# Fused attention, token/channel mixer and gated convolution: the last half of z is finished between the gated stage's first tiles, and GpSimd makes z's low parts after the last chunk is scaled

## The chip, the cores and the metric

The kernel runs on one core of one Trainium2 chip. The metric is device time in microseconds (us) of one execution. The kernel before takes 728.95 us, the median of 3 runs (728.38 to 729.12).

## What is computed

Three stages follow one another, all in float32, for a batch of 4 sequences of 768 positions and 384 channels (8 heads of 48):

```python
# 1: linear attention with a decay
f = sigmoid(f_logit)
for t in range(S):
    state = f[:, :, t, :, None] * state + einsum('bhd,bhe->bhde', k[:, :, t], v[:, :, t])
    y[:, :, t] = einsum('bhd,bhde->bhe', q[:, :, t], state)
# 2: mixer over tokens, then over channels (x is y, heads side by side)
u = x + (relu(x.T @ w_tok1) @ w_tok2).T
z = u + relu(u @ w_ch1) @ w_ch2
# 3: gated feed-forward with a convolution of 3 taps along the sequence
h = relu(z @ w_in)
gate = sigmoid(conv3(h, conv_w))
out = (h * gate) @ w_out
```

## The kernel before

**High and low halves.** A float32 matmul is made of three matmuls in the format float32r: each operand is split into a top part (`..._hl[0]`, a copy rounded to that format) and a low part (`..._hl[1]`, the operand minus its top part), and `product` issues top x top, top x low and low x top. Nearly all of TensorE's work is recorded at line 445 for that reason. ScalarE makes the top parts, VectorE or GpSimd the low parts.

**Stages.** `mixed(b, nxt)` is the mixer of batch `b`. After `tokens(b)` it goes through `NIT` = 24 steps `n`, 12 of the first half of the positions and 12 of the second. While it runs, the slots of `SLOTS[n]` do the attention of batch `b + 1` in 6 chunks `c` of 128 positions, chunk 4 from step 12 on and chunk 5 from step 15 on. For the last batch (`B - 1`) there is no next one, and no slots. Then `gated(b)` runs for all four batches: `FF` = 8 tiles `f` a batch. `gated_in` on TensorE makes a tile's h in 18 matmuls (two halves of 9, banks 3 and 4), ScalarE copies it out through a ReLU (`gated_h`, two instructions), VectorE convolves it in three instructions (`conv_acc`), ScalarE takes the sigmoid (`gate`), VectorE multiplies (`gated_g`, writes `g_sb`), ScalarE makes the top part (`gated_hi`), VectorE the low part (`gated_lo`), and TensorE multiplies by w_out in `gated_out`: 12 matmuls that need the top part and 6 that need the low part. TensorE's order in the first batch is in(0), in(1), in(2), out(0), in(3), out(1), and so on: from tile 3 on, 36 matmuls a tile.

**z.** The mixer's result for half a sequence (`half` 0 or 1) is made in three pieces `d`. `residual` on VectorE adds to the accumulator the top part of u (first loop, counts `z_part`) and then its low part (second loop, counts `z_done`). `top_of_z` on ScalarE copies z's top part into a stage buffer (`z_high`), `low_of_z` on GpSimd makes its low part in place (`z_lows`), and `z_store` on SyncE's DMA queue stores both in DRAM. `z_load(b)` brings a whole batch of z back for the gated stage. Each batch is loaded from there, so the last half of batch 3 is not needed until batch 3's turn in the gated stage.

**Order.** Each engine runs its own instruction stream in the order of the code, and waits on semaphores: an instruction that waits holds all behind it on its engine. Only `gated_out`'s first piece in the first batch waits for `z_part`, since its banks held z's accumulators. GpSimd's stream in its loop over batches is `scale(b, c)` (two products that need the chunk's decays, line 373 and 377), `low_of_x` (line 385) of the chunk two earlier, and `low_of_z(b - 1, ...)` (line 410).

Of the kernel before, what the change touches and what calls it, by code (L numbers as in the profile page):

```python
# [20 lines left out]
F32 = mybir.dt.float32  # L21
F32R = mybir.dt.float32r
I32 = mybir.dt.int32
ALU = mybir.AluOpType
# [12 lines left out]
def build(nc, q, k, v, f_logit, q_t, k_t, f_t, v_rows, w_tok1, w_tok2, w_ch1, w_ch2, w_in, conv_w, w_out, out):  # L37
    B, H, S, D = q.shape
    DM = H * D
    NCH = S // P  # L40
    NPR = H // 2
    HP = P // 2
    HALF = S // 2
    HCH = HALF // P
    KD = DM // P
# [6 lines left out]
    NU = 2 * KD  # L52
# [10 lines left out]
    with ctx:  # L63
        def sb(name, shape, dt=F32, stack=None):
            return (stack or ctx).enter_context(nc.sbuf_tensor(name, shape, dt))

        def sem(name):
            return ctx.enter_context(nc.semaphore(name))
# [8 lines left out]
        u_hl = [sb(f"u_{x}", [P, KD, S], F32R, mixing) for x in "hl"]  # L77
        h2_hl = [[sb(f"h2_{x}{i}", [P, HALF], F32R, mixing) for i in range(2)] for x in "hl"]
        z_out = sb("z_out", [P, KD, HALF], F32, mixing)
# [96 lines left out]
        acc_done, z_part, z_done = sem("acc_done"), sem("z_part"), sem("z_done")  # L176
# [14 lines left out]
        def wait(eng, s, n):  # L191

            if not isinstance(n, int) or n > 0:
                eng.wait_ge(s, n)
# [143 lines left out]
        def _(pool):  # L338
# [28 lines left out]
            def scale(b, c):  # L367
                g = NCH * b + c
                here = 32 * (NCH // 2 * b + c // 2 + 1)
                k = k_raw[c % 2][:, :, :]  # L370
                wait(pool, k_here[c % 2], here)
                wait(pool, inverses, g + 1)
                pool.tensor_tensor(k, k, inv_p[:, :, :], ALU.mult).then_inc(k_scaled, 1)  # L373
                wait(pool, y_done, g - 1)
                wait(pool, q_here[c % 2], here)
                wait(pool, products, g + 1)
                pool.tensor_tensor(q_sc[c % 2][:, :, :], q_raw[c % 2][:, :, :], p_sb[:, :, :],
                                   ALU.mult).then_inc(q_scaled, 1)
# [3 lines left out]
            def low_of_x(b, c):  # L382
                g = NCH * b + c
                wait(pool, x_hi, g + 1)
                pool.tensor_tensor(x_hl[1][:, c, :], x_full[:, c, :], x_hl[0][:, c, :].bitcast(F32),
                                   ALU.subtract).then_inc(x_lo, 1)
# [20 lines left out]
            def low_of_z(b, half):  # L407
                for d in range(KD):
                    wait(pool, z_high, NU * b + KD * half + d + 1)
                    pool.tensor_tensor(z_low[:, d, :], z_out[:, d, :], z_top[:, d, :].bitcast(F32),  # L410
                                       ALU.subtract).then_inc(z_lows, 1)

            with pool.Fori(1, B) as b:
                for c in range(NCH):
                    scale(b, c)
                    if c > 1:
                        low_of_x(b, c - 2)
                    if c == NCH - 2:
                        low_of_z(b - 1, 0)
                low_of_x(b, NCH - 2)  # L420
                low_of_x(b, NCH - 1)
                low_of_z(b - 1, 1)
# [225 lines left out]
        def _(act):  # L648
# [69 lines left out]
            def top_of_z(b, half):  # L718
                for d in range(KD):
                    wait(act, z_done, NU * b + KD * half + d + 1)  # L720
                    act.activation(z_top[:, d, :], z_out[:, d, :], ACT.Copy).then_inc(z_high, 1)
# [42 lines left out]
            def gated_h(b, f):  # L764
                n = FF * b + f
                wait(act, g_done, n - 1)
                for half in range(2):
                    wait(act, in_ps, 2 * n + half + 1)
                    act.activation(h_sb[f % 2][:, 1 + half * HALF:1 + (half + 1) * HALF],
                                   bank[3 + half][:, 0:HALF], ACT.Relu).then_inc(h_done, 1)  # L770

            def gated(b):
                for f in range(FF):
                    n = FF * b + f
                    if n != 1:
                        gated_h(b, f)
                    if n == 0:
                        gated_h(0, 1)
                        top_of_z(B - 1, 1)
                    if f:  # L780
                        gated_hi(b, f - 1)
                    wait(act, conv_step, 3 * n + 3)
                    act.activation(gate[f % 2][:, :], conv_acc[f % 2][:, :], ACT.Sigmoid).then_inc(gates, 1)  # L783
                    if f == 0 and b:
                        outputs(b - 1)
                gated_hi(b, FF - 1)
# [18 lines left out]
            for b in range(B):  # L805
                gated(b)
# [4 lines left out]
        def _(dve):  # L811
# [132 lines left out]
            def mixed(b, nxt):  # L944
                for j in range(TK):
                    wait(dve, h1_hi, TK * b + j + 1)
                    dve.scalar_tensor_tensor(h1_hl[1][:, j, :], mix[TOK1_BANK[j]][:, 0:DM], 0.0, h1_hl[0][:, j, :].bitcast(F32),
                                             ALU.max, ALU.subtract).then_inc(h1_lo, 1)
                for i in range(NU):
                    half, d = divmod(i, KD)  # L950
                    at = slice(half * HALF, (half + 1) * HALF)
                    wait(dve, u_hi, NU * b + i + 1)
                    dve.tensor_tensor(u_hl[1][:, d, at], mix[TOK2_BANK[i]][:, 0:HALF],
                                      u_hl[0][:, d, at].bitcast(F32), ALU.subtract).then_inc(u_lo, 1)
                for n in range(NIT):
                    wait(dve, h2_hi, NIT * b + n + 1)
                    dve.scalar_tensor_tensor(h2_hl[1][n % 2][:, :], mix[3 + n % 2][:, 0:HALF], 0.0,  # L957
                                             h2_hl[0][n % 2][:, :].bitcast(F32), ALU.max, ALU.subtract).then_inc(h2_lo, 1)
                    if n == FC:
                        residual(b, 0)  # L960
                    if nxt is not None:
                        for stage_ in SLOTS[n]:
                            slot(nxt, *stage_)
                if nxt is not None:
                    settle(nxt)
                residual(b, 1)

            def residual(b, half):

                at = slice(half * HALF, (half + 1) * HALF)  # L970
                for d in range(KD):
                    wait(dve, z_kept[d], 32 * (2 * b + half))
                    wait(dve, acc_done, NU * b + KD * half + d + 1)
                    dve.tensor_tensor(z_out[:, d, :], mix[d][:, 0:HALF], u_hl[0][:, d, at].bitcast(F32),
                                      ALU.add).then_inc(z_part, 1)
                for d in range(KD):
                    wait(dve, z_part, NU * b + KD * half + d + 1)
                    dve.tensor_tensor(z_out[:, d, :], z_out[:, d, :], u_hl[1][:, d, at].bitcast(F32),
                                      ALU.add).then_inc(z_done, 1)

            for i in range(2):
                for tile, pad in ((f_raw, PAD_LOGIT), (k_raw, 0.0), (q_raw, 0.0)):
# [18 lines left out]
            def gated_lo(b, f):  # L1001
                n = FF * b + f
                wait(dve, g_hi, n + 1)
                dve.tensor_tensor(g_hl[1][f % RING][:, :], g_sb[f % 2][:, :],
                                  g_hl[0][f % RING][:, :].bitcast(F32), ALU.subtract).then_inc(g_lo, 1)

            def gated(b):
                for f in range(FF):
                    n = FF * b + f
                    if f:  # L1010
                        gated_g(b, f - 1)
                    if f == FF - 1:
                        gated_lo(b, f - 1)
                    h, acc = h_sb[f % 2], conv_acc[f % 2]
                    wait(dve, gates, n - 1)
                    wait(dve, h_done, 2 * n + 2)
                    dve.tensor_scalar(acc[:, :], h[:, 0:S], conv_sb[:, f, 0:1], None, ALU.mult).then_inc(conv_step, 1)
                    for tap in range(1, CW):
                        wait(dve, conv_step, CW * n + tap)
                        dve.scalar_tensor_tensor(acc[:, :], h[:, tap:tap + S], conv_sb[:, f, tap:tap + 1], acc[:, :],  # L1020
                                                 ALU.mult, ALU.add).then_inc(conv_step, 1)
                    if 0 < f < FF - 1:
                        gated_lo(b, f - 1)
                    if f == 0 and b:
                        outputs(b - 1)
                gated_g(b, FF - 1)
                gated_lo(b, FF - 1)
# [9 lines left out]
            for b in range(B):  # L1037
                gated(b)
# [33 lines left out]
```

## Time and profile before

| | |
|---|---|
| median of 3 runs | 728.95 us (728.38 to 729.12) |
| the profiled execution, its own time | 727.55 us |
| its span, first to last instruction | 725.8 us |
| TensorE busy | 673.0 us, 93% |
| VectorE / ScalarE / GpSimd busy | 401.8 / 223.1 / 154.6 us |

The profile is of one execution. In it PE is TensorE's matmuls, PEld its weight loads, DVE VectorE, ACT ScalarE, POOL GpSimd and SP SyncE, which issues DMAs; L721 is line 721 of the kernel before. Times of rows are counted from the start of the span. The mixer of the last batch ends at about 516 us, and the gated stage follows.

### The profile page before, as it was taken

The numbers are of one execution on the slowest core, as the hardware profiler recorded it, in microseconds if no ns is written. First come the engines' busy times: TensorE is split into PE (matmuls) and PEld (weight loads), VectorE is DVE, ScalarE is ACT, GpSimd is POOL, SyncE is SP. The second block draws the span as 40 slices with busy tenths as digits, with TensorE's granted clock in tenths as the row PEclk, the third lists the DMA queues.
The fourth block names the chain that finished last, engine by engine and source line by source line (L and its number), as shares of the span: only waits on it lengthen the run. The fifth ranks groups of instructions, "written<-read, shape, count | busy, mean of one in ns | idle before, by whom it ended". The sixth has DMA issues, their size and how long they took to land.

```text
span 725.8 us, 13281 instructions
## 1 busy us (share of the span) xinstructions
PE 673.0 (93%) x5120; PEld 650.8 (90%) x5120; DVE 401.8 (55%) x698; ACT 223.1 (31%) x418; POOL 154.6 (21%) x135
## 2 busy tenths in 40 slices
PE   2765799999999999989999999999989999999996
PEld 1654699999999999989998999999989999999996
DVE  5897154583345565135457232131496777776874
ACT  1442122322222232122223222121244443543542
POOL 2555313132211324012115122425100000000000
PEclk9955799999999999999999999999999999999999
DMA  4675211230142121051222026311100403200101
GB/s 120 215 177 149 38 33 46 66 99 2 38 127 61 49 68 55 2 156 33 67 66 77 2 94 232 133 54 55 39 28 14 183 1 115 82 1 1 65 1 65
DMA packets 51026, 52.82 MB, mean 73 GB/s; under 512 B 4272, under 2 KB 46512, under 8 KB 50960
## 3 DMA queue, kind: packets, MB, share of 16 engines
q1 hardware_dynamic: 50048, 48.78, 22.2%
q0 software_dynamic: 912, 3.16, 1.4%
q8 instruction: 42, 0.69, 0.4%
q14 instruction: 24, 0.20, 0.1%
HBM read 37.76 MB, written 14.16 MB: 72 GB/s over the span
## 4 chain that ended last, share of the span: by engine, by line
PE 83%; DVE 8%; issue 3%; DMA 2%; ACT 2%; POOL 2%; DVEq 0%; SPq 0%; POOLq 0%; ACTq 0%
PE bank L445 72%; PE bank L472 3%; PE bank L494 3%; PE bank L501 1%; DVE p_sb L832 1%; PE bank L483 1%; PE bank L461 1%; PE bank L530 1%; DMA stage<-in_moe_w_ch 1%; DVE attn L858 1%; DVE state L878 1%; DMA v_nat<-in_v_rows 1%; DVE w_ch_l L883 1%; DVE conv_acc L1020 1%; DVE inv_p L839 1%
## 5 line engine op out<-in xcount | busy, mean ns | idle before, releaser
L957 DVE SCALAR_TENSOR_TENSOR h_l<-bank,h_h 128x384 fp32r<-128x384 f32 x96 | 53.1, 556 | 164.0 <-ACT h_h L741 163.9
L741 ACT ACTIVATE h_h<-bank 128x384 fp32r<-128x384 f32 x96 | 47.2, 491 | 239.4 <-PE bank L445 239.4
L445 PE MATMUL bank<-h_h,w_ch_h 128*128 128x384 f32 x288 | 100.7, 350 | 0.0
L445 PE MATMUL bank<-h_h,w_ch_l 128*128 128x384 f32 x288 | 96.6, 336 | 0.0
L445 PE MATMUL bank<-u_h,w_ch_l 128*128 128x384 f32 x288 | 96.3, 335 | 0.0
L445 PE MATMUL bank<-u_h,w_ch_h 128*128 128x384 f32 x288 | 96.2, 334 | 0.0
L445 PE MATMUL bank<-u_l,w_ch_h 128*128 128x384 f32 x288 | 96.2, 334 | 0.0
L373 POOL TENSOR_TENSOR k_raw<-k_raw,inv_p 128x512 f32<-128x512 f32 x24 | 30.9, 1286 | 220.3 <-DVE inv_p L839 220.3
L445 PE MATMUL bank<-w_out_h,g_h 128*128 128x384 f32 x192 | 64.4, 335 | 3.2 <-ACT g_h L802 3.2
L1020 DVE SCALAR_TENSOR_TENSOR conv_acc<-h_sb,conv_sb,conv_acc 128x768 f32<-128x768 f32 x64 | 65.2, 1019 | 2.3
L445 PE MATMUL bank<-h_l,w_ch_h 128*128 128x384 f32 x288 | 65.4, 334 | 0.0
L445 PE MATMUL bank<-w_out_l,g_h 128*128 128x384 f32 x192 | 64.2, 334 | 0.0
L445 PE MATMUL bank<-z_h,w_in_l 128*128 128x384 f32 x192 | 64.1, 334 | 0.0
L445 PE MATMUL bank<-z_h,w_in_h 128*128 128x384 f32 x192 | 64.1, 334 | 0.0
L445 PE MATMUL bank<-z_l,w_in_h 128*128 128x384 f32 x192 | 64.1, 334 | 0.0
L445 PEld LDWEIGHTS bank<-h_h,w_ch_h 128*128 128x128 f32 x288 | 54.0, 187 | 4.2
L445 PEld LDWEIGHTS bank<-h_h,w_ch_l 128*128 128x128 f32 x288 | 54.1, 188 | 0.0
L445 PEld LDWEIGHTS bank<-u_l,w_ch_h 128*128 128x128 f32 x288 | 54.1, 188 | 0.0
L445 PEld LDWEIGHTS bank<-u_h,w_ch_l 128*128 128x128 f32 x288 | 54.1, 188 | 0.0
L445 PEld LDWEIGHTS bank<-u_h,w_ch_h 128*128 128x128 f32 x288 | 54.1, 188 | 0.0
L445 PEld LDWEIGHTS bank<-h_l,w_ch_h 128*128 128x128 f32 x288 | 51.5, 188 | 0.0
L783 ACT ACTIVATE gate<-conv_acc 128x768 f32<-128x768 f32 x32 | 27.1, 847 | 72.3 <-DVE conv_acc L1020 72.3
(110 smaller groups left out, 1222.3 us busy)
## 6 DMA issues: line engine op xcount, KB each, us to landing
f_raw<-in_f_t SPq DMA_DIRECT2D x48, 96.0 KB, 2.7
k_raw<-in_k_t SPq DMA_DIRECT2D x48, 96.0 KB, 2.4
q_raw<-in_q_t SPq DMA_DIRECT2D x48, 96.0 KB, 2.6
v_nat<-in_v_rows SPq DMA_DIRECT2D x24, 192.0 KB, 2.8
stage<-in_moe_w_ch SPq DMA_DIRECT2D x6, 768.0 KB, 4.7
z_scratch_h<-stage SPq DMA_DIRECT2D x24, 192.0 KB, 1.9
z_scratch_l<-z_out SPq DMA_DIRECT2D x24, 192.0 KB, 1.9
z_h<-z_scratch_h SPq DMA_DIRECT2D x4, 1152.0 KB, 6.0
```

The costliest lines, as they stand in the source:

```text
L373: pool.tensor_tensor(k, k, inv_p[:, :, :], ALU.mult).then_inc(k_scaled, 1)
L445: mm = pe.matmul(dst, stationary(a), moving(c), start=start and n == 0, stop=stop and n == len(parts_) - 1, **kw)
L461: mm = pe.transpose(kt_bank(b)[:, p * P:(p + 1) * P], k_raw[c % 2][:, p, :], ident[:, :])
L472: mm = pe.matmul(dst[:, p * P:(p + 1) * P], k_raw[c % 2][rows, p, :], q_sc[c % 2][rows, p, :], start=True, stop=True)
L483: mm = pe.matmul(kv_bank(b, c)[rows, i * D:(i + 1) * D], k_row[:, p, rows], v_nat[c % 2][:, i * D:(i + 1) * D], start=True, stop=True)
L494: mm = pe.matmul(dst[rows, i * D:(i + 1) * D], attn[i % 2][:, i // 2, rows], v_nat[c % 2][:, i * D:(i + 1) * D], start=i == 0, stop=c == 0 ...
L501: mm = pe.matmul(dst[rows, p * 2 * D:(p + 1) * 2 * D], q_sc[c % 2][:, p, rows], state[:, p, :], start=False, stop=True, skip_group_check=True)
L530: pe.matmul(dst[:, c * P:(c + 1) * P], x_full[:, half * HCH + c, d * P:(d + 1) * P], ident[:, :], start=c == 0, stop=False, is_transpose=T ...
L741: act.activation(h2_hl[0][n % 2][:, :], mix[3 + n % 2][:, 0:HALF], ACT.Relu).then_inc(h2_hi, 1)
L783: act.activation(gate[f % 2][:, :], conv_acc[f % 2][:, :], ACT.Sigmoid).then_inc(gates, 1)
L957: dve.scalar_tensor_tensor(h2_hl[1][n % 2][:, :], mix[3 + n % 2][:, 0:HALF], 0.0, h2_hl[0][n % 2][:, :].bitcast(F32), ALU.max, ALU.subtrac ...
L1020: dve.scalar_tensor_tensor(acc[:, :], h[:, tap:tap + S], conv_sb[:, f, tap:tap + 1], acc[:, :], ALU.mult, ALU.add).then_inc(conv_step, 1)
```

## The change

VectorE leaves the second loop of `residual` for the last half of the last batch out of its old place, and does one of its three pieces in each of the gated tiles 1, 2 and 3 of the first batch. ScalarE makes the three top parts of that half behind the gate of tile 4 of the first batch, not ahead of the gate of tile 0; GpSimd's low parts and the stores of that half wait for these. Apart from that, GpSimd makes the first half's low parts of the batch before (`low_of_z(b - 1, 0)`) after chunk 5's `scale`, not after chunk 4's, in each of the three turns of its loop.

```diff
@@ gpsimd, loop over b @@
                     scale(b, c)
                     if c > 1:
                         low_of_x(b, c - 2)
-                    if c == NCH - 2:
-                        low_of_z(b - 1, 0)
+                low_of_z(b - 1, 0)
                 low_of_x(b, NCH - 2)
                 low_of_x(b, NCH - 1)
                 low_of_z(b - 1, 1)
@@ scalar, gated @@
                     if n == 0:
                         gated_h(0, 1)
-                        top_of_z(B - 1, 1)
                     if f:
                         gated_hi(b, f - 1)
                     wait(act, conv_step, 3 * n + 3)
                     act.activation(gate[f % 2][:, :], conv_acc[f % 2][:, :], ACT.Sigmoid).then_inc(gates, 1)
+                    if n == KD + 1:
+                        top_of_z(B - 1, 1)
@@ vector, mixed @@
                 if nxt is not None:
                     settle(nxt)
-                residual(b, 1)
+                    residual(b, 1)
+                else:
+                    residual_top(b, 1)
+
+            def residual_low(b, half, d):
+                at = slice(half * HALF, (half + 1) * HALF)
+                wait(dve, z_part, NU * b + KD * half + d + 1)
+                dve.tensor_tensor(z_out[:, d, :], z_out[:, d, :], u_hl[1][:, d, at].bitcast(F32),
+                                  ALU.add).then_inc(z_done, 1)
@@ vector, gated @@
                     if 0 < f < FF - 1:
                         gated_lo(b, f - 1)
+                    if b == 0 and 0 < f <= KD:
+                        residual_low(B - 1, 1, f - 1)
```

`residual_top` is the first loop of `residual`, unchanged. ScalarE's stream at the start of the gated stage, before, reads as follows (h_sb are the four halves of tiles 0 and 1, stage<-z_out the three top parts of z):

```order
L741 ACTIVATE h_h<-bank 128x384 x9
L769 ACTIVATE h_sb<-bank 128x384 x4
L721 ACTIVATE stage<-z_out 128x384 x3
L783 ACTIVATE gate<-conv_acc 128x768
L802 ACTIVATE g_h<-g_sb 128x768
```

And ScalarE's stream at the same place in the changed kernel, where line 740 is the old 741, 768 the old 769 and 781 the old 783:

```order
L740 ACTIVATE h_h<-bank 128x384 x9
L768 ACTIVATE h_sb<-bank 128x384 x4
L781 ACTIVATE gate<-conv_acc 128x768
L802 ACTIVATE g_h<-g_sb 128x768
L781 ACTIVATE gate<-conv_acc 128x768
```

The three copies are no longer between the halves of tile 1 and the gate of tile 0. ScalarE's stream at tiles 4 and 5 of the changed kernel (line 720 is the old 721):

```order
L768 ACTIVATE h_sb<-bank 128x384 x2
L802 ACTIVATE g_h<-g_sb 128x768
L781 ACTIVATE gate<-conv_acc 128x768
L720 ACTIVATE stage<-z_out 128x384 x3
L768 ACTIVATE h_sb<-bank 128x384 x2
```

The first row is tile 4's h and the last one tile 5's: the copies stand between tile 4's gate and tile 5's h.

VectorE's stream from the end of the mixer on, in the changed kernel (975 and 981 are the old 974 and 978, 1025, 1028, 1006 and 1012 the old 1017, 1020, 998 and 1004):

```order
L957 SCALAR_TENSOR_TENSOR h_l<-bank,h_h 128x384 x11
L975 TENSOR_TENSOR z_out<-bank,u_h 128x384 x3
L1025 TENSOR_SCALAR conv_acc<-h_sb,conv_sb 128x768
L1028 SCALAR_TENSOR_TENSOR conv_acc<-h_sb,conv_sb,conv_acc 128x768 x2
L1006 TENSOR_TENSOR g_sb<-h_sb,gate 128x768
L1025 TENSOR_SCALAR conv_acc<-h_sb,conv_sb 128x768
L1028 SCALAR_TENSOR_TENSOR conv_acc<-h_sb,conv_sb,conv_acc 128x768 x2
L1012 TENSOR_TENSOR g_l<-g_sb,g_h 128x768
L981 TENSOR_TENSOR z_out<-z_out,u_l 128x384
L1006 TENSOR_TENSOR g_sb<-h_sb,gate 128x768
L1025 TENSOR_SCALAR conv_acc<-h_sb,conv_sb 128x768
```

Before, three instructions of the old line 978 stood right behind the three of 974, and none behind a g_l; now one stands behind each of the first three g_l.

GpSimd's stream within its loop, as a difference (k_raw and q_sc are `scale`, x_l `low_of_x`, z_out `low_of_z`):

```order
 L385 TENSOR_TENSOR x_l<-x_full,x_h 128x384
+L194 REGISTER_ALU
+L373 TENSOR_TENSOR k_raw<-k_raw,inv_p 128x512
+L377 TENSOR_TENSOR q_sc<-q_raw,p_sb 128x512
+L385 TENSOR_TENSOR x_l<-x_full,x_h 128x384
 L194 ISA
 L410 TENSOR_TENSOR z_out<-z_out,stage 128x384
```

Chunk 5's two products and the low part of x of chunk 3 now stand ahead of the three low parts of z, and these ahead of the low parts of x of chunks 4 and 5. TensorE's matmuls and the DMA queue's issues keep their order.

## Rows read from the trace of the kernel before

**Rows 1.** The page's first part: busy us (share of the span) and instructions.

```profile
PE 673.0 (93%) x5120; PEld 650.8 (90%) x5120; DVE 401.8 (55%) x698; ACT 223.1 (31%) x418; POOL 154.6 (21%) x135
```

**Rows 2.** Stretches, PE, PEld, DVE, ACT, POOL busy, granted clock, DMA share, GB/s.

```profile
516.00:531.00 15.00, 12.37 (x70) 11.73 (x69) 11.42 (x15) 6.11 (x12) 3.66 (x3) 1.00 0.22 79
531.00:709.00 178.00, 178.00 (x1029) 178.00 (x1028) 134.32 (x155) 77.41 (x125) 0.00 (x0) 1.00 0.13 47
```

**Rows 3.** Timeline of PE: start, us, what, [idle before it <- releaser].

```profile
525.22 0.34 PE L445 MATMUL bank<-z_h,w_in_l 128*128 128x384 f32 x1
527.19 0.44 PE L445 MATMUL bank<-w_out_h,g_h 128*128 128x384 f32 x1 [1.63 <-ACT g_h L802]
...
529.23 0.34 PE L445 MATMUL bank<-w_out_l,g_h 128*128 128x384 f32 x1
530.56 1.32 PE L445 MATMUL bank<-w_out_h,g_l 128*128 128x384 f32 x6 [0.99 <-DVE g_l L1004]
```

**Rows 4.** Timeline of ACT in the same stretch.

```profile
522.47 0.49 ACT L769 ACTIVATE h_sb<-bank 128x384 f32<-128x384 f32 x1 [1.07 <-PE bank L445]
522.86 1.34 ACT L721 ACTIVATE stage<-z_out 128x384 fp32r<-128x384 f32 x3
524.10 0.83 ACT L783 ACTIVATE gate<-conv_acc 128x768 f32<-128x768 f32 x1
526.29 0.84 ACT L802 ACTIVATE g_h<-g_sb 128x768 fp32r<-128x768 f32 x1 [1.36 <-DVE g_sb L998]
```

**Rows 5.** Timeline of DVE in the same stretch.

```profile
517.36 1.49 DVE L978 TENSOR_TENSOR z_out<-z_out,u_l 128x384 f32<-128x384 f32 x3
...
520.63 2.07 DVE L1020 SCALAR_TENSOR_TENSOR conv_acc<-h_sb,conv_sb,conv_acc 128x768 f32<-128x768 f32 x2
524.96 1.29 DVE L998 TENSOR_TENSOR g_sb<-h_sb,gate 128x768 f32<-128x768 f32 x1 [2.26 <-ACT gate L783]
526.18 1.35 DVE L1017 TENSOR_SCALAR conv_acc<-h_sb,conv_sb 128x768 f32<-128x768 f32 x1
527.57 2.08 DVE L1020 SCALAR_TENSOR_TENSOR conv_acc<-h_sb,conv_sb,conv_acc 128x768 f32<-128x768 f32 x2
529.56 0.95 DVE L1004 TENSOR_TENSOR g_l<-g_sb,g_h 128x768 fp32r<-128x768 f32 x1
```

**Rows 6.** Timeline of POOL in the same stretch.

```profile
523.45 3.66 POOL L410 TENSOR_TENSOR z_out<-z_out,stage 128x384 fp32r<-128x384 f32 x3 [18.74 <-ACT stage L721]
```

**Rows 7.** Lines 998 and 1017 from 531 to 600: ns min/median/max.

```profile
L998 DVE TENSOR_TENSOR g_sb<-h_sb,gate x12: 949/960/960, 530.6 to 595.5; 128x768 f32<-128x768 f32 x12
L1017 DVE TENSOR_SCALAR conv_acc<-h_sb,conv_sb x12: 614/620/622, 531.4 to 598.0; 128x768 f32<-128x768 f32 x12
```

**Rows 8.** Timeline of POOL in the first turn of its loop.

```profile
156.59 1.12 POOL L385 TENSOR_TENSOR x_l<-x_full,x_h 128x384 fp32r<-128x384 f32 x1
157.66 3.04 POOL L410 TENSOR_TENSOR z_out<-z_out,stage 128x384 fp32r<-128x384 f32 x3
164.27 1.29 POOL L373 TENSOR_TENSOR k_raw<-k_raw,inv_p 128x512 f32<-128x512 f32 x1 [3.56 <-DVE inv_p L839]
...
166.76 1.00 POOL L385 TENSOR_TENSOR x_l<-x_full,x_h 128x384 fp32r<-128x384 f32 x1
```

**Rows 9.** Timeline of DVE beside it.

```profile
155.74 2.18 DVE L878 TENSOR_TENSOR state<-state,carry 48x192 f32<-48x192 f32 x2
...
169.39 0.72 DVE L878 TENSOR_TENSOR state<-state,carry 48x192 f32<-48x192 f32 x2
172.43 0.56 DVE L957 SCALAR_TENSOR_TENSOR h_l<-bank,h_h 128x384 fp32r<-128x384 f32 x1 [2.32 <-ACT h_h L741]
```

**Rows 10.** Who waited for whom, PE: us in total, times, longest.

```profile
PE bank L461 <- DVE state L878: 2.2, 3, 0.8
```

**Rows 11.** Timeline of ACT: the first half of tile 5's h.

```profile
546.02 0.49 ACT L769 ACTIVATE h_sb<-bank 128x384 f32<-128x384 f32 x1 [0.53 <-PE bank L445]
```

**Rows 12.** Timeline of the SP queue: the load of batch 2's z.

```profile
560.15 0.39 SPq L315 DMA_DIRECT2D z_h<-z_scratch_h  x1
```

More of the change, by code:

```diff
@@ L965, in mixed, with residual_top @@
                     settle(nxt)
-                residual(b, 1)
-            def residual(b, half):
+                    residual(b, 1)
+                else:
+                    residual_top(b, 1)
+            def residual_top(b, half):
                 at = slice(half * HALF, (half + 1) * HALF)
@@ L975, in residual @@
                                       ALU.add).then_inc(z_part, 1)
+            def residual_low(b, half, d):
[3 more added lines that the diff above has]
+                                  ALU.add).then_inc(z_done, 1)
+            def residual(b, half):
+                residual_top(b, half)
                 for d in range(KD):
-                    wait(dve, z_part, NU * b + KD * half + d + 1)
-                    dve.tensor_tensor(z_out[:, d, :], z_out[:, d, :], u_hl[1][:, d, at].bitcast(F32),
-                                      ALU.add).then_inc(z_done, 1)
+                    residual_low(b, half, d)
             for i in range(2):
```

## The prediction

> **What bounds the kernel now.** I read the page's first part, and see that TensorE is busy for 673.0 of 725.8 us [rows 1]. What is not TensorE's work can end the kernel earlier only where it makes TensorE wait. So I read busy time by stretch next: from 531 to 709 us TensorE is busy for 178.00 of 178.00 us, but in the first 15 us of the gated stage only for 12.37 [rows 2]. The change touches just this hole, and the hole is followed by 178 us without slack, so what is won there comes out at the end unshortened, and the kernel's tail hangs on TensorE's last tile as before.
>
> TensorE's timeline shows the hole in two pieces: 1.63 us idle before the first product with w_out, ended by ScalarE's g_h, and 0.99 us before the six products with the low part, ended by VectorE's g_l [rows 3]. Their causes are in the other engines' timelines. ScalarE finishes tile 1's h at 522.47 + 0.49 = 522.96, then does z's three copies from 522.86, and starts the gate of tile 0 only at 524.10 [rows 4]; what that gate waits for on VectorE, the convolution, ended at 520.63 + 2.07 = 522.70 [rows 5]. VectorE then stood idle for 2.26 us until the gate was there, and went through g_sb, the three instructions of tile 1's convolution, and g_l without a pause [rows 5]. Two of these five were slow: g_sb took 1.29 us and the first convolution instruction 1.35 us [rows 5], against medians of 0.960 and 0.620 in the next twelve tiles [rows 7]. In just that time GpSimd makes z's low parts, from 523.45 to 527.11 [rows 6]; after it GpSimd does nothing in that stage [rows 2].
>
> **The change, part by part.**
>
> *ScalarE's copies leave.* The gate of tile 0 can start when the last h is through and the convolution is done. The copies started at 522.86, right behind that h, and 522.70 is earlier, so I let the gate start at 522.86: 524.10 - 522.86 = 1.24 us earlier [rows 4, 5].
>
> *GpSimd's low parts leave with them*, since they wait for the copies. g_sb goes from 1.29 to 0.96 us, a gain of 0.33, and the first convolution instruction from 1.35 to 0.62, a gain of 0.73 [rows 5, 7]. The two behind it (2.08) and g_l (0.95) stay.
>
> *What TensorE makes of it.* g_h comes earlier by 1.24 + 0.33 = 1.57 us, so the first product with w_out starts at 527.19 - 1.57 = 525.62 [rows 3]. The product before it starts at 525.22, and products follow one another by about 0.18 us ((529.23 - 527.19) / 11), so 0.2 us of waiting are left and the 1.57 count. The twelve top products take 12 x 0.18 = 2.2 us and end their turn at 527.8. g_l comes 1.24 + 0.33 + 0.73 = 2.30 us earlier, so the six low products start at 530.56 - 2.30 = 528.26 [rows 3, 5]. That is later than 527.8: VectorE's chain still decides, and a wait of about 0.4 us stays. The gain at this place is all of 2.30 us.
>
> *VectorE's three low additions leave the old place.* They took 1.49 us ahead of tile 0's convolution [rows 5]. No gain: that convolution waits for tile 0's h, and the gate's start above is bound by tile 1's h, which TensorE sets.
>
> *They come back in tiles 1 to 3*, one each, 0.55 us at most (1.49 / 3 is 0.50) [rows 5]. In these tiles TensorE needs 36 products, 36 x 178.00 / 1029 = 6.2 us [rows 2]; VectorE needs 0.62 + 2.08 + 0.95 + 0.96 + 0.55 = 5.2 us [rows 5, 7], so it gains on TensorE by 1 us a tile. Tightest is tile 1. The first addition starts behind g_l, at about 528.2, and delays tile 1's g_sb to 528.7; it ends at 529.7 and its g_h at 530.5, while TensorE, from 528.26 on, has 6 + 18 products to do and wants it at 528.26 + 24 x 0.173 = 532.4. Tile 1's g_l follows at 529.7 + 0.6 + 2.1 + 0.9 = 533.3 and is wanted twelve products later, at 534.5. The smallest margin is 1.2 us, more than twice the addition. Price: nothing; the cover is TensorE's product time, and were it gone, each addition would cost 0.5.
>
> *ScalarE's copies behind tile 4's gate.* Behind them waits tile 5's h, before which ScalarE was idle for 0.53 us [rows 11]. Copies of 1.34 us push its first half back by 1.34 - 0.53 = 0.8 us. The second half comes from TensorE nine products (1.6 us) later and is on time, and VectorE's convolution waits for both halves. TensorE wants the bank of the first half only a whole tile (6.2 us) after it began to fill it, over 3 us on. Price: nothing.
>
> *GpSimd's low parts in tile 5* run beside VectorE again and cost it up to 0.33 + 0.73 = 1.06 us once. It has 6.2 - 4.6 = 1.6 us to spare in a tile by then (4.6 without the addition). Price: nothing.
>
> *The stores.* SyncE's queue issues z's last six stores in order, ahead of the load of batch 2's z, at 560.15 [rows 12]. Tile 5's first h will be ready at 546.02 - 2.30 = 543.7, so the copies run at about 543.2 to 544.5 and the low parts to about 547.5 [rows 6, 11]; batch 2's load will be due at 560.15 - 2.30 = 557.9. 10 us remain. Batch 3's z is loaded later still.
>
> *The move in GpSimd's loop*, three times. Chunk 5's `scale` gains nothing: before it GpSimd stood idle for 3.56 us, waiting for VectorE's inv_p, with z's low parts long done [rows 8]. The low parts will now start behind the x_l that ends at 166.76 + 1.00 = 167.8 and run to 170.8 [rows 8]. There VectorE updates the state at 169.39, twice in 0.72 us together. The same pair took 2.18 us at 155.74, when GpSimd was at its x_l (156.59) and, before that, at the end of `scale` [rows 8, 9]. So 2.18 - 0.72 = 1.46 us are added to VectorE, which ends at 171.6 and has its next instruction at 172.43 [rows 9]. TensorE wants this state only with the last chunk's output. Price: nothing.
>
> The rule that speaks against this part is in the Trainium skill, SBUF — State Buffer, "Who interferes with whom": a VectorE instruction with two SBUF inputs and a GpSimd one that reads SBUF exclude each other for a whole instruction, whoever starts first. By that rule each of the two updates would wait for at most one low part of about 1.0 us, 2.0 us instead of 1.46, and end at 172.1, still ahead of 172.43; the sum would be the same. The trace agrees with it as far as it goes (1.09 us instead of 0.36 for each update).
>
> **Sum.** -1.24 - 0.33 - 0.73 = -2.30 us. Against the profiled execution's own 727.55 us (its span of 725.8 and 1.75 around it) that gives 725.25. That execution is 1.40 us below the median of the runs shown, 728.95, so for the median I predict 728.95 - 2.30 = 726.65, 0.32% less.
>
> The bounds: if only the copies matter, -1.24. If all idle time of the hole goes, 1.63 + 0.99 = -2.62 [rows 3].
>
> **Rivals.**
>
> *Half of it.* VectorE's two slow instructions may not be GpSimd's doing: g_sb is also the first instruction after a wait. Against it: the slow ones are just those within GpSimd's 3.66 us. Then only 1.24 comes: 727.7.
>
> *It doesn't do what it says.* Another wait ends at the same moment, and TensorE starts no earlier: g_h also needs nothing else by the code, but the product with w_out waits for three further semaphores, and the instruction streams of two engines are laid out anew. For it speaks only that a wait is put down to one releaser. 728.95.
>
> *More.* TensorE waits 2.2 us in total, three times, for a state update that runs beside GpSimd [rows 10]. If z's low parts, which start at 157.66 while that update still runs (155.74 + 2.18 = 157.92) [rows 8, 9], hold it up, their move gives back up to these 2.2 us: 724.45. Against it: the overlap is only 0.26 us, and the instructions that run beside nearly all of it are not z's.
>
> *Slower.* z's low parts in their new place meet the state update of chunk 4. It decides only if the delay reaches what TensorE waits for: beyond 0.8 us (172.43 - 171.6) it pushes VectorE's next h_l. If the 1.46 us were paid in full in each of three turns, the change would cost 4.38 - 2.30 = +2.1: 731.0. Against it: the margin above, and that h_l itself is not wanted before a whole block of products.
>
> **How the numbers follow.** The forecast has a chance of 0.72, half of it 0.09, nothing 0.09, more 0.05, slower 0.05. Medians of three scatter by some tenths (the runs shown span 0.74 us), so the forecast's own range is 725.9 to 727.4; the range reaches from 725.7, a little beyond all idle time gone, to 728.2, which takes in half of it. That leaves out 0.19. A measurement of this kernel can tell about 0.2% from no change, 1.46 us: below 727.49 is faster. The forecast is there but for 0.02 of its chance, "more" too, and a third of "half": 0.77. No measurable change: 0.16. Slower: 0.07.
>
> **What would show it.** In the changed kernel's profile: the gate of tile 0 directly behind tile 1's h; g_sb near 0.96 and the first convolution instruction near 0.62 us there; TensorE's waits at this place 0.1 to 0.3 and 0.4 us in place of 1.63 and 0.99; no new wait of TensorE in tiles 1 to 6; the state update of chunk 4 slow, near 1.1 us each, without a wait behind it. A wait of TensorE for g_l or h_sb in tiles 1 to 6, or one for VectorE's h_l near 172 us, would make the prediction wrong.

## The result and the profile after

The changed kernel takes 727.27 us in the median of 22 runs, the kernel before 729.34 in as many runs beside it: 2.07 us less, a ratio of 0.997 with a 95% interval of 0.996 to 0.998. The forecast was 2.30 less. Single runs scatter more than the three of before showed: 725.69 to 730.08 for the changed kernel and 728.22 to 731.57 for the one before.

The profiled execution takes 727.15 us with a span of 725.4, only 0.4 below that of before. So the place itself has to be compared, not the two spans. TensorE's timeline of the changed kernel, from the first product of the gated stage to the first low product of tile 0:

```profile
517.95 0.33 PE L444 MATMUL bank<-z_h,w_in_h 128*128 128x384 f32 x1
...
527.13 0.34 PE L444 MATMUL bank<-z_h,w_in_l 128*128 128x384 f32 x1
527.54 0.45 PE L444 MATMUL bank<-w_out_h,g_h 128*128 128x384 f32 x1
...
529.56 0.34 PE L444 MATMUL bank<-w_out_l,g_h 128*128 128x384 f32 x1
530.17 1.32 PE L444 MATMUL bank<-w_out_h,g_l 128*128 128x384 f32 x6 [0.27 <-DVE g_l L1012]
```

The product with which the stage starts stood here in the kernel before:

```profile
516.03 0.33 PE L445 MATMUL bank<-z_h,w_in_h 128*128 128x384 f32 x1
```

I call this stretch, from the stage's first product to the first low product of tile 0, the opening. It took 530.56 - 516.03 = 14.53 us before [rows 3] and takes 530.17 - 517.95 = 12.22 now: 2.31 us less. The first idle time, 1.63 us, is gone but for a gap that no row flags (527.54 is 0.41 behind the last start, where 0.18 is the pace), and of 0.99 us 0.27 are left.

Busy time by stretch, with the columns of [rows 2]: 14.66 of 15 us where it was 12.37, and still no gap behind.

```profile
516.00:531.00 15.00, 14.66 (x84) 14.03 (x83) 9.59 (x14) 5.17 (x9) 0.00 (x0) 1.00 0.00 0
531.00:709.00 178.00, 178.00 (x1029) 178.00 (x1028) 135.72 (x157) 78.01 (x127) 3.71 (x3) 1.00 0.15 54
```

ScalarE's, VectorE's and GpSimd's timelines of the changed kernel at the same place, one after the other:

```profile
524.39 0.49 ACT L768 ACTIVATE h_sb<-bank 128x384 f32<-128x384 f32 x1 [1.07 <-PE bank L444]
524.77 0.84 ACT L781 ACTIVATE gate<-conv_acc 128x768 f32<-128x768 f32 x1
526.64 0.85 ACT L802 ACTIVATE g_h<-g_sb 128x768 fp32r<-128x768 f32 x1 [1.03 <-DVE g_sb L1006]
```

```profile
525.65 0.96 DVE L1006 TENSOR_TENSOR g_sb<-h_sb,gate 128x768 f32<-128x768 f32 x1 [1.03 <-ACT gate L781]
526.52 0.61 DVE L1025 TENSOR_SCALAR conv_acc<-h_sb,conv_sb 128x768 f32<-128x768 f32 x1
527.17 2.07 DVE L1028 SCALAR_TENSOR_TENSOR conv_acc<-h_sb,conv_sb,conv_acc 128x768 f32<-128x768 f32 x2
529.16 0.95 DVE L1012 TENSOR_TENSOR g_l<-g_sb,g_h 128x768 fp32r<-128x768 f32 x1
530.03 0.55 DVE L981 TENSOR_TENSOR z_out<-z_out,u_l 128x384 f32<-128x384 f32 x1
```

```profile
545.58 3.71 POOL L410 TENSOR_TENSOR z_out<-z_out,stage 128x384 fp32r<-128x384 f32 x3 [38.86 <-ACT stage L720]
```

The gate now starts 0.38 us behind the start of tile 1's last h (524.77 - 524.39), where it stood 1.63 behind (524.10 - 522.47) [rows 4]: 1.25 us won. g_sb took 1.29 and takes 0.96, the first convolution instruction 1.35 and 0.61 [rows 5]. GpSimd's low parts are 20 us away.

Why the spans differ by 0.4 only: the stage starts 1.92 us later in this execution, 517.95 against 516.03. It is there in two pieces. In the mixer of each batch one product of `tokens` waits for h_h; I take it as a mark, and call the time from one mark to the next a turn. The first mark is at 87.53 in place of 86.38, ahead of anything that was moved. The middle turn, from the second mark to the third, takes 320.15 - 202.09 = 118.06 us in place of 318.23 - 200.96 = 117.27; in another execution of the changed kernel (changed_again below) it takes 116.90, so this is scatter too. The rows of the changed kernel:

```profile
87.53 0.44 PE L444 MATMUL bank<-w_tok_h,h_h 128*128 128x384 f32 x1 [0.25 <-ACT h_h L726]
202.09 0.44 PE L444 MATMUL bank<-w_tok_h,h_h 128*128 128x384 f32 x1 [0.25 <-ACT h_h L726]
312.42 0.41 PE L444 MATMUL bank<-x_h,w_tok_h 128*128 128x384 f32 x1 [2.40 <-issue]
315.65 0.44 PE L444 MATMUL bank<-x_h,w_tok_h 128*128 128x384 f32 x1 [0.38 <-issue]
320.15 0.44 PE L444 MATMUL bank<-w_tok_h,h_h 128*128 128x384 f32 x1 [0.25 <-ACT h_h L726]
434.96 0.44 PE L444 MATMUL bank<-w_tok_h,h_h 128*128 128x384 f32 x1 [0.31 <-ACT h_h L726]
```

And those of the kernel before:

```profile
86.38 0.44 PE L445 MATMUL bank<-w_tok_h,h_h 128*128 128x384 f32 x1 [0.25 <-ACT h_h L727]
200.96 0.44 PE L445 MATMUL bank<-w_tok_h,h_h 128*128 128x384 f32 x1 [0.25 <-ACT h_h L727]
310.77 0.41 PE L445 MATMUL bank<-x_h,w_tok_h 128*128 128x384 f32 x1 [1.88 <-issue]
318.23 0.44 PE L445 MATMUL bank<-w_tok_h,h_h 128*128 128x384 f32 x1 [0.25 <-ACT h_h L727]
433.04 0.44 PE L445 MATMUL bank<-w_tok_h,h_h 128*128 128x384 f32 x1 [0.31 <-ACT h_h L727]
```

Taken as differences of these rows, the first turn is 114.56 us now and 114.58 before, the third 114.81 in both, the last mixer up to the gated stage 82.99 in both, and from the first low product to the end of the span it is 195.2 in both. The difference between the two executions is +1.15 ahead of the first turn, +0.79 in the middle turn (idle time put down to "issue", for which the profile shows no cause, is 1.88 us there before, and 2.40 and 0.38 in the changed kernel), and -2.31 in the opening: -0.37, against -0.4 of the spans.

In GpSimd's loop, VectorE's and GpSimd's timelines of the changed kernel where the low parts of z now stand:

```profile
170.52 1.64 DVE L878 TENSOR_TENSOR state<-state,carry 48x192 f32<-48x192 f32 x2
173.56 0.56 DVE L957 SCALAR_TENSOR_TENSOR h_l<-bank,h_h 128x384 fp32r<-128x384 f32 x1 [1.40 <-ACT h_h L740]
```

```profile
165.42 1.29 POOL L373 TENSOR_TENSOR k_raw<-k_raw,inv_p 128x512 f32<-128x512 f32 x1 [6.57 <-DVE inv_p L839]
...
168.87 3.07 POOL L410 TENSOR_TENSOR z_out<-z_out,stage 128x384 fp32r<-128x384 f32 x3
```

The state update of chunk 4 takes 1.64 us in place of 0.72 [rows 9], and VectorE still idles 1.40 us behind it (2.32 before). GpSimd's idle time ahead of chunk 5's product grew from 3.56 [rows 8] to 6.57 us: it waits for inv_p as before. TensorE's waits of the changed kernel still hold the state update of chunk 3 unchanged [rows 10]:

```profile
PE bank L460 <- DVE state L878: 2.2, 3, 0.8
```

### The profile page after: what moved, and what is told of

Same layout as the page of the kernel before. It is cut to its first block, busy times and chain, and to the rows that moved or that the text cites. A ratio compares the mean times of both kernels' runs of the same rounds, so it can differ in the third digit from the quotient of the medians.

```text
span 725.4 us, 13281 instructions
## 1 busy us (share of the span) xinstructions
PE 672.8 (93%) x5120; PEld 650.5 (90%) x5120; DVE 404.6 (56%) x698; ACT 222.8 (31%) x418; POOL 154.5 (21%) x135
## 4 chain that ended last, share of the span: by engine, by line
PE 83%; DVE 8%; issue 3%; DMA 2%; ACT 2%; POOL 2%; DVEq 0%; SPq 0%; POOLq 0%; ACTq 0%
PE bank L444 73%; PE bank L471 3%; PE bank L493 3%; PE bank L500 1%; DVE p_sb L832 1%; PE bank L482 1%; PE bank L460 1%; PE bank L529 1%; DMA stage<-in_moe_w_ch 1%; DVE attn L858 1%; DVE state L878 1%; DMA v_nat<-in_v_rows 1%; DVE w_ch_l L883 1%; DVE conv_acc L1028 1%; DVE inv_p L839 1%
```

## The experiments

Each kernel was timed beside the kernel before on the same chip, and a profile was taken of it. Since runs scatter by some us and the opening by hundredths, the opening is the sharper measure; the times can say only roughly whether it arrives at the end.

**Each half of the change alone.** The changed kernel with GpSimd's order of before:

```diff
+                    if c == NCH - 2:
+                        low_of_z(b - 1, 0)
-                low_of_z(b - 1, 0)
                 low_of_x(b, NCH - 2)
```

> The changed kernel with GpSimd's low parts of the first half back behind chunk 4. By the prediction the whole gain is in the gated stage: from TensorE's first product of that stage to the first low product of tile 0 it took 14.53 us before and 12.22 in the changed kernel, and it should be 12.2 here too; the time 2.1 to 2.3 us below before. Rival: the move in GpSimd's loop gives a part, then less than 1.7 us are left here.

The opening is 530.96 - 518.75 = 12.21 us, the time 727.22 against 730.18, ratio 0.9951 (0.9932 to 0.9971). And the reverse, the kernel before with GpSimd's new order only:

> The kernel before with only GpSimd's low parts of the first half moved behind chunk 5. By the prediction no change: the state update of chunk 4 becomes slow (0.8 to 1.1 us each in place of 0.35) with nobody waiting for it, and TensorE's three waits for the state update of chunk 3 stay at 2.2 us in total. Rival 'more': these 2.2 us go, the time falls by up to 2.2. Rival 'slower': up to 4.4 us more.

The opening is 531.92 - 517.38 = 14.54 us, the time 730.17 against 730.18, ratio 0.9994 (0.9981 to 1.0007). Its state update of chunk 4 and its wait on TensorE:

```profile
170.61 1.60 DVE L877 TENSOR_TENSOR state<-state,carry 48x192 f32<-48x192 f32 x2
```

```profile
PE bank L460 <- DVE state L877: 2.2, 3, 0.8
```

The move in GpSimd's loop shows no effect on the time, in either kernel; the opening, and with it the gated stage, holds the gain. The interval of pool_only, 1.4 us less to 0.5 more, leaves no room for the rivals "more" (2.2 less) and "slower" (4.4 more).

**The copies without the additions.** The kernel before with only ScalarE's copies moved:

```diff
                         gated_h(0, 1)
-                        top_of_z(B - 1, 1)
...
+                    if n == KD + 1:
+                        top_of_z(B - 1, 1)
```

> The kernel before with only ScalarE's three copies moved behind the gate of tile 4; VectorE's three additions stay ahead of tile 0's convolution. By the prediction the additions were hidden there: the stretch from TensorE's first product of the gated stage to the first low product of tile 0 is 12.2 us as in the changed kernel (14.53 before), the time 2.1 to 2.3 us below before. Rival: the additions are part of what was won; then the stretch is 0.3 to 1.4 us longer than 12.2.

The opening is 529.96 - 517.75 = 12.21 us, just that of the changed kernel, with VectorE's additions back in their old place. The time is 728.7 against 730.18, ratio 0.9978 (0.9964 to 0.9993); the 2.3 us are 0.9968, inside the interval. The additions' move brings nothing, as forecast. This rests on the opening: by the medians this kernel is 1.48 us slower than gated_only on the same chip, though the two openings are equal and the profiled executions need 195.2 us behind it in both. VectorE's idle time ahead of tile 0's convolution is 1.14 us here, and 2.54 in other kernels that have the additions gone (adds_before_g_l below): it only waits longer.

**GpSimd's share by itself.** The kernel before, with its low parts held back by one wait and nothing else:

```diff
+            wait(pool, gates, KD + 2)
             low_of_z(B - 1, 1)
```

> The kernel before with only GpSimd's last three low parts held back until the gate of tile 4 is done; ScalarE's copies stay in front of the gate of tile 0. By the prediction VectorE's two slow instructions are GpSimd's doing: tile 0's g_sb takes 0.96 us (1.29 before), tile 1's first convolution instruction 0.62 (1.35), and the stretch of 14.53 us becomes 13.5, the time 1.06 lower. Rival 'half': they are slow because they come behind a wait; then they stay at 1.29 and 1.35 and the stretch at 14.5.

The three instructions in question, in this kernel:

```profile
528.27 0.96 DVE L999 TENSOR_TENSOR g_sb<-h_sb,gate 128x768 f32<-128x768 f32 x1 [2.26 <-ACT gate L784]
529.15 0.61 DVE L1018 TENSOR_SCALAR conv_acc<-h_sb,conv_sb 128x768 f32<-128x768 f32 x1
529.80 2.07 DVE L1021 SCALAR_TENSOR_TENSOR conv_acc<-h_sb,conv_sb,conv_acc 128x768 f32<-128x768 f32 x2
```

g_sb still comes behind a wait of 2.26 us for the gate, as before, and takes 0.96. The opening is 532.79 - 519.34 = 13.45, 1.08 us less than before, where 1.06 was the term. The time is 729.45 against 730.18, ratio 0.9986 (0.9972 to 1.0). This ends the rival "half": the 1.08 us are GpSimd's doing, and the other 1.23 the copies' own.

**The copies moved, but not far enough.** The kernel before with the copies directly behind the gate of tile 0:

```diff
                         gated_h(0, 1)
-                        top_of_z(B - 1, 1)
...
+                    if n == 0:
+                        top_of_z(B - 1, 1)
```

> The kernel before with ScalarE's three copies directly behind the gate of tile 0, and VectorE's additions where they were. The gate comes 1.24 us earlier, but GpSimd's low parts now run beside tile 1's convolution. By the prediction VectorE's waits for GpSimd are on the way to g_l: one to two instructions are held by 0.4 to 1.1 us in all, so that the stretch from TensorE's first product of the gated stage to the first low product of tile 0 is 12.6 to 13.3 us (before 14.53, changed 12.22) and the time 1.2 to 1.9 us below before. Rival: GpSimd doesn't hold VectorE; then it is 12.2.

The expectation was too low for the cost, and the time misses it too: the opening is 530.84 - 516.60 = 14.24 us, and the time 728.86 against 728.58, ratio 0.9999 (0.9984 to 1.0013). VectorE and GpSimd:

```profile
524.29 0.96 DVE L999 TENSOR_TENSOR g_sb<-h_sb,gate 128x768 f32<-128x768 f32 x1 [1.02 <-ACT gate L782]
525.17 1.38 DVE L1018 TENSOR_SCALAR conv_acc<-h_sb,conv_sb 128x768 f32<-128x768 f32 x1
526.59 3.33 DVE L1021 SCALAR_TENSOR_TENSOR conv_acc<-h_sb,conv_sb,conv_acc 128x768 f32<-128x768 f32 x2
```

```profile
524.75 4.35 POOL L410 TENSOR_TENSOR z_out<-z_out,stage 128x384 fp32r<-128x384 f32 x3 [19.48 <-ACT stage L721]
```

The gate came 1.24 us earlier, but the three low parts now meet all three convolution instructions and hold them by 1.38 - 0.61 = 0.77 and 3.33 - 2.07 = 1.26 us, 2.03 in all. 12.22 + 2.03 = 14.25, which is the 14.24 measured. I had counted one or two instructions held; it was every one. So it is not enough for the copies to leave the gate's way: what they release on GpSimd must leave as well, and tile 4 is far enough for both.

**Is it VectorE's chain that TensorE waits for?** The changed kernel with the three additions directly ahead of tile 0's g_l:

```diff
+                    if b == 0 and f == 1:
+                        for d in range(KD):
+                            residual_low(B - 1, 1, d)
                     if 0 < f < FF - 1:
                         gated_lo(b, f - 1)
-                    if b == 0 and 0 < f <= KD:
-                        residual_low(B - 1, 1, f - 1)
```

> The changed kernel with all three of VectorE's additions directly ahead of tile 0's g_l. By the prediction VectorE's chain to g_l decides when TensorE's low products start: the stretch grows by three additions, 1.4 to 1.5 us, from 12.22 to 13.7, TensorE waits 1.7 us for g_l in place of 0.27, and the time is 0.6 to 0.9 us below before. Rival: TensorE waits for something else there; then the stretch stays at 12.2.

TensorE's first low product in it:

```profile
530.08 1.34 PE L444 MATMUL bank<-w_out_h,g_l 128*128 128x384 f32 x6 [1.67 <-DVE g_l L1012]
```

The opening is 530.08 - 516.45 = 13.63 us, 1.41 more than the changed kernel's, and the wait 1.67. The time is 728.83 against 728.58, ratio 1.0 (0.9987 to 1.0012), which misses the expectation (0.6 to 0.9 less than before); 0.9 us less, a ratio of 0.9988, lies at the edge of its interval. In the profiled execution the shorter opening does arrive at TensorE's last products, 719.28 - 530.08 = 189.20 us behind it as in the changed kernel (719.37 - 530.17 = 189.20), but the six stores behind them take longer, and the span ends 7.2 us after these products instead of 6.0. Here and then in the changed kernel:

```profile
719.28 1.21 PE L444 MATMUL bank<-w_out_h,g_l 128*128 128x384 f32 x6
720.29 3.36 SPq L322 DMA_DIRECT2D out<-y_out  x6
```

```profile
719.37 1.21 PE L444 MATMUL bank<-w_out_h,g_l 128*128 128x384 f32 x6
720.38 2.83 SPq L322 DMA_DIRECT2D out<-y_out  x6
```

Whether other executions lose time there as well is not shown, so the missing 0.9 us stays open. In the opening the order of the additions matters: ahead of g_l they cost nearly their full 1.49 us, behind it nothing.

**How much cover is behind g_l.** The changed kernel with all three additions behind tile 0's g_l:

```diff
-                    if b == 0 and 0 < f <= KD:
-                        residual_low(B - 1, 1, f - 1)
+                    if b == 0 and f == 1:
+                        for d in range(KD):
+                            residual_low(B - 1, 1, d)
```

> The changed kernel with all three of VectorE's additions behind tile 0's g_l, where it has one. In the changed kernel's trace tile 1's g_l ends at 534.95 us and TensorE takes it up at 536.53, a margin of 1.58; two more additions take 0.94 of it. By the prediction the cover holds: no wait of TensorE in tiles 1 to 6, stretch 12.2 us, time as the changed kernel. Rival: the margin is smaller than it looks, and TensorE waits for tile 1's g_h or g_l.

The opening is 530.96 - 518.74 = 12.22 us, and from 510 to 700 us TensorE waits for nothing but this g_l:

```profile
PE bank L444 <- DVE g_l L1012: 0.3, 1, 0.3
```

The time is 727.49 against 729.63, ratio 0.9972 (0.9955 to 0.9988), as the changed kernel. The cover holds three additions in one tile; spreading them over three was not needed.

**The changed kernel again**, without an edit, on the chip of the next one:

> The changed kernel as it is, on the same chip as the others: 2.1 to 2.3 us below before, stretch 12.2 us.

The time is 726.67 against 728.58, ratio 0.9969 (0.9955 to 0.9983), the opening 529.28 - 517.06 = 12.22 us.

**A version that beats both.** What the change leaves is TensorE's threefold wait for the state update of chunk 3. In this kernel the first half's additions leave VectorE's way there, in the mixer:

```diff
                     if n == FC:
-                        residual(b, 0)
+                        residual_top(b, 0)
                     if nxt is not None:
                         for stage_ in SLOTS[n]:
                             slot(nxt, *stage_)
+                    if n == FC + 2:
+                        for d in range(KD):
+                            residual_low(b, 0, d)
@@ scalar, mixed @@
-                    if n == FC + 2:
+                    if n == FC + 4:
                         top_of_z(b, 0)
```

> The changed kernel, in which in addition VectorE's three low additions of the first half stand behind the state update of chunk 3 (step 14), not ahead of the slots of step 12, and ScalarE's copies two steps later. Theory: TensorE's three waits for that state update (2.2 us in all) come from VectorE's being behind by these 1.5 us of additions; they go, and the time is another 1.5 to 2.5 us below the changed kernel, 3.7 to 4.7 below before. Rival: GpSimd, whose products hold the state update, sets its end; then the waits stay near 2 us and the time is that of the changed kernel.

The time is 724.53 against 728.58, ratio 0.9945 (0.9927 to 0.9962): 4.05 us below the kernel before, and 2.14 below the changed kernel on the same chip. VectorE around the state update, in the changed kernel and then in this one:

```profile
149.46 1.49 DVE L981 TENSOR_TENSOR z_out<-z_out,u_l 128x384 f32<-128x384 f32 x3
...
153.92 1.23 DVE L839 TENSOR_TENSOR_SCAN inv_p<-decay,ends 128x512 f32<-128x512 f32 x1
...
156.89 2.18 DVE L878 TENSOR_TENSOR state<-state,carry 48x192 f32<-48x192 f32 x2
```

```profile
151.88 1.23 DVE L839 TENSOR_TENSOR_SCAN inv_p<-decay,ends 128x512 f32<-128x512 f32 x1
...
154.78 0.74 DVE L874 TENSOR_TENSOR state<-bank,state 48x192 f32<-48x192 f32 x2 [0.62 <-PE bank L500]
155.56 1.46 DVE L878 TENSOR_TENSOR state<-state,carry 48x192 f32<-48x192 f32 x2
157.05 1.50 DVE L984 TENSOR_TENSOR z_out<-z_out,u_l 128x384 f32<-128x384 f32 x3
```

VectorE had no idle time ahead of this state in the changed kernel and has 0.62 us now: it was behind, by the additions. TensorE has no wait for the state update left in any turn. GpSimd still holds the update (1.46 us in place of 0.72): its products are released by inv_p, and in both kernels the update ends 3.9 us behind the end of inv_p (159.07 - 155.15 and 157.02 - 153.11). So the rival of the expectation is half right: GpSimd helps to set the update's end, but the additions stood ahead of inv_p, and without them inv_p, GpSimd's products and the update all come earlier. Whether the waits would also go if GpSimd's products alone left this place was not tried.

The first turn is 200.66 - 86.91 = 113.75 us, 0.8 less; the third 432.33 - 318.52 = 113.81, 1.0 less. The middle turn as a whole, 117.86 us, can't be told from the scatter: it is 118.06 and 116.90 in two executions of the changed kernel. Its part up to the last products of the mixer can: 306.91 - 200.66 = 106.25 us here and 309.33 - 202.09 = 107.24 in the changed kernel, 1.0 less. The rows at this place in this kernel, and then the row of the changed kernel:

```profile
306.91 0.68 PE L444 MATMUL bank<-h_l,w_ch_h 128*128 128x384 f32 x3
309.89 0.41 PE L444 MATMUL bank<-x_h,w_tok_h 128*128 128x384 f32 x1 [2.30 <-issue]
...
311.06 0.52 PE L444 MATMUL bank<-x_l,w_tok_h 128*128 128x384 f32 x1
311.38 0.52 PE L444 MATMUL bank<-x_h,w_tok_l 128*128 128x384 f32 x1
```

```profile
309.33 0.69 PE L444 MATMUL bank<-h_l,w_ch_h 128*128 128x384 f32 x3
```

Behind this point the execution is slower: it needs 11.61 us from there to the next mark, where the two executions of the changed kernel need 10.82 and 9.66. After 2.30 us without a product the granted clock is 0.50 from 311 to 313 us (1.2 of 2.4 GHz), where it is 1.00 in the changed kernel, and products follow one another by 0.32 us instead of 0.17. The three turns together hold 2.8 us of gain by this reading.

## Why the prediction was right

The steps, in its order:

- *The hole at the start of the gated stage, and nothing after it.* Right. From 531 to 709 us TensorE stays busy without a gap, and the stretch behind the opening is as long as before, 195.23 and 195.24 us.
- *The gate starts 1.24 us earlier.* Measured 1.25 in the profile.
- *GpSimd's low parts, 0.33 + 0.73.* Measured 1.08 by itself (low_held).
- *TensorE's low products start 2.30 us earlier, a wait of about 0.4 stays.* The opening shrank by 2.31; the wait that stays is 0.27 by the row, and the product starts 530.17 - 529.56 - 0.18 = 0.43 behind the pace.
- *The additions' old place brings nothing, their new one costs nothing.* Shown by copies_only and adds_in_tile1. The margin at tile 1's g_l was put at 1.2 us and was 1.58: in the changed kernel g_l ends at 534.95 and TensorE takes it up at 536.53.
- *ScalarE's copies and GpSimd's low parts at tiles 4 and 5.* No wait of TensorE there. The low parts hold VectorE by less than the 1.06 allowed for: its convolution of tile 5 takes 0.70 and 2.71 us in place of 0.62 and 2.07, 0.72 in all. The copies push the first half of tile 5's h back by 0.6 us (0.8 was the forecast) and the second not at all.
- *The stores.* They are through in time: the load of batch 2's z is issued at 559.75 us in the changed kernel, 0.40 earlier than before [rows 12], as the whole stage.
- *The move in GpSimd's loop.* Nothing, as said; the state update grew by 0.92 us, not by 1.46, where the trace of before had a pair that met GpSimd elsewhere; the bound was an upper one.

The median moved by 2.07 where the sum says 2.30. The opening accounts for 2.31, and the rest of the trace between 531 us and the end for nothing. The other 0.2 us is within the interval of the ratio (0.4% to 0.2% is 2.9 to 1.5 us); I put it down to scatter. The traces show where it sits: in the eleven profiled executions the first mark lies between 86.38 and 88.88 us and the middle turn between 116.90 and 118.68, while, but for adds_behind_state, the first and the third turn and the last mixer agree to 0.05. The five comparisons of kernels with the opening of 12.2 us give 1.48 to 2.96 us less, so that a single agreement to 0.2 is in part luck.

The range of 725.7 to 728.2 held the median. That it came out at 727.27 and not at the forecast 726.65 is mostly the base: the kernel before has its median at 729.34 in 22 runs, 0.39 above the 728.95 of three. The prediction's parts of the chance for "faster" add up to 0.70 + 0.05 + 0.03 = 0.78, not 0.77, which changes nothing.

What the prediction passed over, though it had the rows: the waits for the state update were taken as something that GpSimd's move might cure, and dismissed with it. They went when VectorE's own additions, 7.4 us ahead of the update, left, and were worth about as much as the change itself: 2.14 us by the medians, 2.8 us by the three turns.

## What to carry to other kernels

Work whose result is needed much later (here z's last half, many tiles on) should leave the start of a stage, where no queue of finished tiles yet covers the other engines; in the steady part the same work cost nothing here. When an instruction is moved, follow what it releases on other engines to where that will run: here half of the gain was ScalarE's own time and half GpSimd's contention, and in the opening a shorter move gave only 0.29 of the 2.31 us. And where single executions scatter by more than the effect, measure between two fixed instructions of the bounding engine: this gave 12.21 or 12.22 us in six executions of five kernels, and 14.53 and 14.54 in two kernels without the gain.

## What the runs showed of the hardware

GpSimd's and VectorE's instructions held each other one by one. In copies_after_gate0 a stream of three GpSimd subtractions (about 1.01 us each alone, 3.04 for three [rows 8]) held each of three VectorE instructions that came in its time: 0.77 us were added to the first and 1.26 to the other two, which took about 1.65 each, and GpSimd's own three took 4.35 us. That VectorE pays about once for each GpSimd instruction, not once for the stream, I had not expected. It agrees with the Trainium skill, SBUF — State Buffer, "Who interferes with whom", whose rule is an exclusive hold for a whole instruction.

TensorE's idle time put down to "issue" where its loop over the batches 1 and 2 starts its second pass is 1.8 to 2.4 us in the eleven traces, and differs between executions of one program (2.40 and 1.82 in two of the changed kernel). In three of the eleven (adds_in_tile1 after 1.82, low_held after 2.14 and adds_behind_state after 2.30 us) the granted clock then falls to 0.50, which is 1.2 of 2.4 GHz, for about 3 us, in the others it stays at 1.00, after 2.40 us idle too. What sets either was not tried.
